# Attention, Fourier mixing and MLP on one core: value loads moved to SyncE and first-weight work moved back in the first batch

## The chip, the cores and the metric

One core of a Trainium2 chip. The metric is the device time of one launch in microseconds; lower is better.

## What is computed

For 4 batches of 576 tokens, 8 heads of 64 (512 features), in fp32:

```python
out_up    = repeat(sm_attn(mean4(q), mean4(k), mean4(v)), 4)       # attention over 144 pooled tokens
out_local = softmax(scale * q @ k.T where |i - j| < 4) @ v         # banded attention
x  = heads_to_features(out_up + out_local)                         # [4, 576, 512]
u  = x + real(fft(fft(x, axis=1), axis=2))
un = (u - mean(u)) / sqrt(var(u) + 1e-6)                           # over the 512 features
x  = u + relu(un @ w_ch1) @ w_ch2                                  # w_ch1 512 x 2048, w_ch2 2048 x 512
gate = sigmoid(causal 5-tap convolution of x along the tokens)
out  = (gate * (x @ w_val)) @ w_out
```

## The kernel before, in words

Each engine runs its own instruction stream, written out by hand; semaphores join them. A step of the outer loop works on the MLP, gate and projections of batch m while the attention, the spectrum and the normalisation of batch m + 1 are fitted between its matmuls. Batch 0 has nothing to be fitted into: `step(0, None)` on every engine is the opening, and only it is touched by the change.

The opening has 13 units per batch: 8 heads of pooled attention (units 0 to 7) and 5 local tiles of two 64-token windows each (units 8 to 12). In step s (a loop of its own on each engine) TensorE makes the scores of unit s, ScalarE the exponential of unit s - 1 and the copy of the transposed probabilities of unit s - 3 (`unit_probT`), VectorE the row maxima, the scaling and so on. TensorE's local scores (`unit_scores`, L479 and L486) wait for the queries and keys of their tile, its value matmuls (`unit_av`, L543 and L550) for the values.

Two queues load. SyncE (`attend_loads`) issues pooled inputs, constants, then the windows: `window(b, t, "qk")` is 3 loads (L427, L429 twice), `window(b, t, "v")` 8 loads (`value_parts`, L433). A window waits until the tile buffer it reuses is read; tiles 2 and 3 have value buffers of their own in the opening. ScalarE issues, between its unit steps, the values of tiles 2 and 3 (`first_value_loads`, L884, 16 loads, steps 2 to 5) and the weights (`WEIGHT_LOADS`: chunks 0 to 3 are w_ch1, 4 to 7 w_ch2, 1 MB each, 8 the Fourier tables).

The weights are split into two 16-bit halves with a common scale. ScalarE squares 8 chunks of each (`weight_square`, L900, into row sums), TensorE adds these over the partitions (`weight_sum`, L642), VectorE turns the sum into a scale by five small operations (`weight_scale`, L1117 to L1126). Then for w_ch1 ScalarE writes the high half of a chunk (`weight_high`, L892) and VectorE the low half (`weight_low`, L1138); `weight_high(c)` waits for low half c - 2. For w_ch2 GpSimd does both (`second_weights`, L1373 to L1379); the first chunk of it stands before its mirrored sums. Dictionaries say at which step each piece stands (`SQUARES`, `W1_HIGH`, `W1_LOW`, and `W1_AT` for the first weight sum and scale).

After the units: each fold (`fold` on VectorE, L1058 to L1074, with one operation on GpSimd, `fold_even`, L1326) makes even and odd parts of a row group, TensorE transforms along the sequence (`mix_seq_first`, L590 and L592; its last five groups stand behind `weight_sum(1)`) and ScalarE copies the spectrum (L828). VectorE's folds stand at its steps 15, 16 and 17. Then for three row groups j: feature transform (`mix_feat`, L635), ScalarE's copy (`odd_part`, L835), VectorE's `combine` with the forward sum (L1084, L1085, L319, L320), the mirrored sum on GpSimd (`mix_rev`, L319 and L320), `statistics` (L1095, L1100), `inv_std` on GpSimd (L1339, L1341), `normalise` on VectorE (L1109), transposes on TensorE (L646), and copies into 16-bit halves (`un_columns` on ScalarE, L844; `columns` on VectorE, L1156). The first MLP matmul (L563) waits for all of these.

Of the kernel before, what the change touches and what calls it, by code (L numbers as in the profile page):

```python
# [37 lines left out]
ROWS = [128, 128, HS - 256]  # L38
# [3 lines left out]
WCH = KD * F // WCW  # L42
# [9 lines left out]
def opening(b):  # L52

    return isinstance(b, int) and b == 0


def fused_kernel(nc, qk_pool, v_pool, qk_win, v_win, w_ch1, w_ch2, w_val, w_out, taps,
# [10 lines left out]
    with ctx:  # L68
        def sb(name, shape, dt=fp32):
            return ctx.enter_context(nc.sbuf_tensor(name, shape, dt))  # L70

        def sem(name):
            return ctx.enter_context(nc.semaphore(name))
# [53 lines left out]
        stats = sb("stats", [128, 6, 6])  # L127
        mv = sb("mv", [128, 3, 2, 2])
        rstd = sb("rstd", [128, 3, 2])
        un = [prob_or_un[:, DM * i:DM * (i + 1)] for i in range(4)]  # L130

        xT = sb("xT", [128, KD, TAPS - 1 + N])
# [80 lines left out]
        bn_done = sem("bn_done")  # L213
        var_eps = sem("var_eps")
        rstd_done = sem("rstd_done")
        un_done = sem("un_done")
        uT_ps = sem("uT_ps")
        unT_ps = sem("unT_ps")
# [24 lines left out]

        POOLING = {3: 2, 5: 3}
        POOLING_FIRST = {1: 1, 3: 2, 5: 3}
        WEIGHT_LOADS = {2: [0], 3: [1], 4: [2], 5: [3], 7: [4], 8: [5], 11: [8, 6], 12: [7]}
        SQUARES = {5: [0, 1], 6: [2, 3], 7: [4, 5], 8: [6, 7], 13: [8], 14: [9, 10], 15: [11], 16: [12, 13]}
        W1_HIGH = {10: [0, 1], 11: [2, 3], 12: [4], 13: [5], 14: [6], 15: [7]}
        FIRST_VALUES = {2: (2, 0), 3: (2, 1), 4: (3, 0), 5: (3, 1)}
        W1_LOW = {11: [0, 1], 12: [2, 3], 13: [4], 14: [5], 15: [6], 16: [7]}  # L250
        SEQ_AT, FEAT_AT = 24, 29
        W1_AT = 9
        TILE_ORDER = [0, 3, 1, 4, 2, 5]
        FOLD_AFTER = [2, 3, 4]
        CONSTS = 6 * 16
# [97 lines left out]
        @block.sync  # L353
        def _(sp):
            def load_pair(b, k):

                free = b * 4 + k - 1 if k >= 2 else b * 4
                if later(free):
                    sp.wait_ge(qk_pooled, free)
                    sp.sem_inc(passed, 1)  # L360
                if k == 0 and later(b):
                    sp.wait_ge(spec, 5 * b)
                    sp.sem_inc(passed, 1)
                if k == 1 and later(b):
                    sp.wait_ge(mixed_o, 3 * b)
                    sp.sem_inc(passed, 1)
                sp.dma_start(raw[k % 2][:], qk_pool[b, k]).then_inc(ld_raw[k % 2], 16)

            def load_v(b, k):
                if later(b):  # L370
                    sp.wait_ge(uT_ps if k == 0 else unT_ps, 6 * b)
                    sp.sem_inc(passed, 1)
                sp.dma_start(raw_values(b, k), v_pool[b, k]).then_inc(ld_vraw[k], 16)

            def attend_loads(b):
                load_pair(b, 0)
                load_pair(b, 1)
                if opening(b):
                    sp.dma_start(id_sb[:], ident).then_inc(ld_id, 16)
                if later(b):  # L380
                    load_v(b, 1)
                load_v(b, 0)
                if opening(b):
                    load_v(b, 1)
                    sp.dma_start(idb_sb[:], identb).then_inc(ld_const, 16)
                    for r in range(4):
                        c = 32 * (r % 2)
                        sp.dma_start(mask_sb[32 * r:32 * r + 32, :, :], mask[32 * r:32 * r + 32, :, c:c + LK]).then_inc(ld_const, 16)
                    sp.dma_start(cw[:], taps).then_inc(ld_const, 16)
                load_pair(b, 2)  # L390
                load_pair(b, 3)

                if not later(b):
                    sp.wait_ge(zeroed, 6)
                    sp.sem_inc(passed, 1)
                window(b, 0, "qk")
                window(b, 1, "qk")
                window(b, 0, "v")
                if opening(b):
                    window(b, 2, "qk")  # L400
                    window(b, 1, "v")
                    window(b, 3, "qk")
                    window(b, 4, "qk")
                    window(b, 4, "v")
                else:
                    window(b, 1, "v")
                    window(b, 2, "qk")
                    window(b, 3, "qk")
                    window(b, 2, "v")
                    window(b, 4, "qk")  # L410
                    window(b, 3, "v")
                    window(b, 4, "v")

            def window(b, t, what):

                done = b * NU + UD + t - 1 if t >= 2 else b * NU
                if opening(b):
                    done = (UD + 1 if t == 4 else 0) if what == "v" else (0, 0, 0, UD + 1, UD + 2)[t]
                if later(done):
                    sp.wait_ge(scores if what == "qk" else av_done, done)  # L420
                    sp.sem_inc(passed, 1)
                if what == "qk":
                    q_tile, k_tile, landed, _ = keys(b, t)
                    if opening(b) and t == 2:
                        sp.wait_ge(zeroed, 7)
                        sp.sem_inc(passed, 1)
                    sp.dma_start(q_tile, qk_win[b, t, :, :, 0:128]).then_inc(landed, 16)  # L427
                    for j in range(2):
                        sp.dma_start(k_tile[D * j:D * j + D, :, j, :], qk_win[b, t, D * j:D * j + D, :, 128:128 + 2 * WK]).then_inc(landed, 16)  # L429
                else:  # L430
                    for j in range(2):
                        for dst, src in value_parts(b, t, j):
                            sp.dma_start(dst, src).then_inc(values(b, t)[1], 16)  # L433


            attend_loads(0)
            with sp.Fori(0, B - 1) as it:
                attend_loads(it + 1)

            sp.wait_ge(st_out[0], (B * 4 + 1) * 16)  # L440
            sp.wait_ge(st_out[1], (B * 4 + 1) * 16)
# [344 lines left out]
        def _(act):  # L786
# [68 lines left out]
            def un_columns(b, i):  # L855
                act.wait_ge(unT_ps, 6 * b + i + 1)
                columns(column_banks(b, i)[1], unT[:, 0], i).then_inc(unT_hi, 1)

            def load_weights(c):

                if c < KD:
# [12 lines left out]
                elif c < 2 * KD + 3:  # L874
# [1 line left out]
                    if c == 2 * KD + 1:  # L876
                        act.wait_ge(w1_split, WCH)
                    act.dma_start(w, dram.rearrange("(k p) f -> p k f", p=128)).then_inc(ld_wvo, 16)

            def first_value_loads(t, j):  # L880

                act.wait_ge(zeroed, 6)
                for dst, src in value_parts(0, t, j):
                    act.dma_start(dst, src).then_inc(ld_v_first[t - 2], 16)  # L884

            def weight_high(c):

# [29 lines left out]
            def step(b, m):  # L917
                for s in range(SLOTS if m is not None else S0 + NU + LAG_AV):
                    if m is None:
                        if s in FIRST_VALUES:  # L920
                            first_value_loads(*FIRST_VALUES[s])
                        for c in WEIGHT_LOADS.get(s, []):
                            load_weights(c)
                    if m is not None:
# [28 lines left out]
                    if m is not None and s == CONV_AT[-1] + 1:  # L953
                        gate_e(m, 0)
                if m is None:
                    for c in range(WCH + 6, 2 * WCH):
                        weight_square(c)
                    for g in range(5):
                        spectrum(b, g)
# [3 lines left out]
                    load_weights(2 * KD + 1)  # L963
                    for i in range(6):
                        u_columns(b, i, m)
                        un_columns(b, i)
                else:
                    if b is not None:
# [24 lines left out]
        def _(dve):  # L993
# [199 lines left out]
            def step(b, m):  # L1193
# [4 lines left out]
                for s in range(SLOTS if m is not None else S0 + NU + LAG_AV + 4):  # L1198
# [41 lines left out]
                    if m is None:  # L1240
                        if s == W1_AT:
                            weight_scale(0)
                        for c in W1_LOW.get(s, []):
                            weight_low(c)
                if m is None:
                    nc.vector.memset(xT[:, :, 0:TAPS - 1], 0.0)
                    weight_scale(1)
                    combine(b, 0)
                    statistics(b, 0)
                    combine(b, 1)  # L1250
                    normalise(b, 0)
                    statistics(b, 1)
                    combine(b, 2)
                    normalise(b, 1)
                    columns(b, 0)
                    statistics(b, 2)
                    columns(b, 1)
                    normalise(b, 2)
                    for i in range(2, 6):
                        columns(b, i)  # L1260
                elif b is None:
# [44 lines left out]
        def _(pool):  # L1306
# [28 lines left out]
            def inv_std(b, j):  # L1335
                pool.wait_ge(bn_done, 3 * b + j + 1)
                r = ROWS[j]
                pool.sem_inc(passed, 1)
                nc.gpsimd.tensor_scalar(rstd[0:r, j, :], mv[0:r, j, :, 1], 1e-6, None, ALU.add).then_inc(var_eps, 1)  # L1339
                pool.wait_ge(var_eps, 3 * b + j + 1)  # L1340
                pt(rstd[0:r, j, :], rstd[0:r, j, :], mhalf[0:r, :], ALU.pow).then_inc(rstd_done, 1)  # L1341

            def step(b):
                if later(b):
# [8 lines left out]
                    pool.wait_ge(w_scale, 2)  # L1353
                    second_weights(0)
                for j in range(3):
                    mix_rev(b, j)
                    inv_std(b, j)
                if opening(b):
                    second_weights(1)
# [133 lines left out]
```

## Time and profile before

| | us |
|---|---|
| three runs | 770.13, 776.55, 775.72 (median 775.72) |
| profiled execution | 773.44 |
| its span, first to last instruction | 771.7 |
| TensorE busy | 714.0 (93%) |
| VectorE busy | 386.6 (50%) |
| ScalarE busy | 193.6 (25%) |
| GpSimd busy | 152.3 (20%) |
| mean granted clock of TensorE | 0.986 |

The profile is of one execution. Busy time is the union of an engine's instructions; issuing a DMA is not counted. In rows PE is TensorE, DVE VectorE, ACT ScalarE, POOL GpSimd, SP SyncE; a q behind the name means the engine's sequencer, which issues DMAs. Times are from the start of the span. The granted clock is 1.00 at 2.4 GHz and 0.50 at 1.2 GHz.

### The profile page before, as it was taken

How to read it: one execution, taken by the hardware profiler on the slowest of the kernel's cores; microseconds unless marked ns; L12 is line 12 of the kernel's file. 1: busy time of each engine (PE TensorE's matmuls, PEld its weight loads, DVE VectorE, ACT ScalarE, POOL GpSimd, SP SyncE). 2: the span in 40 equal slices, each digit the busy share in tenths (PEclk: the TensorE clock that was granted, in tenths of full speed). 3: DMA queues.
4: the chain of work that ended last, by engine and by line, in shares of the span. 5: the costliest groups of instructions: out<-in, count | busy, mean ns of one | idle time of the engine just before them, and what ended most of it. 6: DMA issues, size and time to landing. Idle time of an engine off the chain costs nothing.

```text
span 771.7 us, 14781 instructions
## 1 busy us (share of the span) xinstructions
PE 714.0 (93%) x5960; PEld 537.8 (70%) x5960; DVE 386.6 (50%) x925; ACT 193.6 (25%) x417; POOL 152.3 (20%) x131
## 2 busy tenths in 40 slices
PE   2579949999999998999999999999999999999998
PEld 1444536877767776777777777777777777777776
DVE  4456585554554862543553882543553861123452
ACT  1545522322212132222212122222212122111201
POOL 8001677991101311000101311000101300000000
PEclk9999978999999999999999999999999999999999
DMA  9994138022000137022000127022000000000001
GB/s 263 296 254 103 58 112 197 19 66 64 11 1 32 39 91 176 3 59 66 15 1 31 35 67 204 3 59 63 18 1 1 1 32 31 1 1 2 1 18 44
DMA packets 42246, 48.96 MB, mean 63 GB/s; under 512 B 4803, under 2 KB 35846, under 8 KB 41094
## 3 DMA queue, kind: packets, MB, share of 16 engines
q1 hardware_dynamic: 32608, 31.06, 16.1%
q10 hardware_dynamic: 9574, 16.99, 7.2%
q8 instruction: 47, 0.77, 0.5%
q14 instruction: 17, 0.14, 0.1%
HBM read 43.32 MB, written 4.72 MB: 62 GB/s over the span
## 4 chain that ended last, share of the span: by engine, by line
PE 76%; DVE 7%; DMA 5%; SPq 5%; POOL 4%; issue 2%; ACT 1%; ACTq 0%; POOLq 0%; DVEq 0%
PE P L563 23%; PE Y L580 22%; PE P L696 4%; PE Y L685 4%; PE A L592 3%; PE Y L696 3%; SPq L429 2%; SPq L433 2%; DMA kl<-qk_win 2%; PE A L550 2%; DMA out<-ot 2%; PE A L543 2%; PE A L533 2%; DVE prob_or_un L1109 2%; PE A L646 1%
## 5 line engine op out<-in xcount | busy, mean ns | idle before, releaser
L580 PE MATMUL Y<-hT,w 128*128 128x288 f16 x1536 | 215.2, 286 | 0.0
L563 PE MATMUL P<-unT,w_wv 128*128 128x288 f16 x1536 | 210.8, 288 | 4.3 <-DVE hT L1144 3.5
L1144 DVE SCALAR_TENSOR_TENSOR hT<-P,hT 128x288 f16<-128x288 f32 x128 | 58.3, 457 | 250.8 <-ACT hT L820 250.3
L563 PEld LDWEIGHTS P<-unT,w_wv 128*128 128x128 f16 x1536 | 149.4, 99 | 48.6 <-issue 6.9
L580 PEld LDWEIGHTS Y<-hT,w 128*128 128x128 f16 x1536 | 145.7, 98 | 42.2 <-issue 5.9
L820 ACT ACTIVATE hT<-P 128x288 f16<-128x288 f32 x128 | 52.4, 411 | 214.9 <-PE P L563 213.3
L1180 DVE SCALAR_TENSOR_TENSOR gate<-xT,cw,gate 128x288 f32<-128x288 f32 x128 | 68.5, 535 | 4.5
L791 ACT ACTIVATE prob_or_un<-prob_or_un 73x288 f32<-73x288 f32 (+1 forms) x52 | 23.3, 448 | 90.0 <-DVE prob_or_un L1017 86.4
L1315 POOL MEMSET x<- 1x512 f32 x4 | 2.1, 517 | 210.1 <-ACT x L809 210.1
L319 POOL TENSOR_TENSOR x<-x,fb 128x256 f32<-128x256 f32 (+1 forms) x12 | 12.1, 1005 | 105.5 <-DVE fb L1085 105.5
L696 PE MATMUL P<-shared,wo 128*128 128x288 f32 x128 | 32.1, 409 | 0.7 <-DVE shared L1190 0.5
L696 PE MATMUL Y<-shared,wo 128*128 128x288 f32 x128 | 32.1, 409 | 0.5 <-DVE shared L1190 0.5
L685 PE MATMUL P<-xT,w_wv 128*128 128x288 f32 x128 | 32.5, 408 | 0.0
L685 PE MATMUL Y<-xT,w_wv 128*128 128x288 f32 x128 | 32.0, 408 | 0.0
L696 PEld LDWEIGHTS P<-shared,wo 128*128 128x128 f32 x128 | 24.0, 190 | 8.2 <-DVE shared L1190 1.9
L696 PEld LDWEIGHTS Y<-shared,wo 128*128 128x128 f32 x128 | 24.0, 190 | 7.4 <-DVE shared L1190 1.0
L685 PEld LDWEIGHTS Y<-xT,w_wv 128*128 128x128 f32 x128 | 24.1, 190 | 6.5
L685 PEld LDWEIGHTS P<-xT,w_wv 128*128 128x128 f32 x128 | 23.8, 190 | 6.7 <-DVE shared L1190 0.6
L1326 POOL TENSOR_TENSOR fa<-x 128x512 f32<-128x512 f32 (+1 forms) x12 | 18.2, 1519 | 48.1 <-ACT x L812 23.3
L592 PE MATMUL A<-sdft,pair_or_folded 128*128 128x289 f32 (+3 forms) x84 | 27.6, 452 | 0.0
L1011 DVE TENSOR_REDUCE mx<-A 73x2 f32<-73x288 f32 (+1 forms) x39 | 17.9, 459 | 14.9 <-PE A L486 9.2
L1109 DVE TENSOR_SCALAR prob_or_un<-x,mv,rstd 128x512 f32<-128x512 f32 (+2 forms) x24 | 21.1, 916 | 7.2 <-POOL rstd L1341 7.2
(167 smaller groups left out, 840.0 us busy)
## 6 DMA issues: line engine op xcount, KB each, us to landing
kl<-qk_win SPq DMA_DIRECT2D x38, 140.0 KB, 7.0
ql<-qk_win SPq DMA_DIRECT2D x19, 256.0 KB, 5.9
vl<-v_win SPq DMA_DIRECT2D x72, 65.0 KB
pair_or_folded<-qk_pool SPq DMA_DIRECT2D x8, 580.0 KB, 5.8
pair_or_spectrum<-qk_pool SPq DMA_DIRECT2D x8, 580.0 KB, 6.2
out<-ot ACTq DMA_DIRECT2D x32, 144.0 KB, 1.8
w_wv<-w_ch ACTq DMA_DIRECT2D x4, 1024.0 KB, 11.1
w<-w_ch ACTq DMA_DIRECT2D x4, 1024.0 KB, 11.2
```

Source lines behind the costliest of these rows:

```text
L563: last = mm(P[s % 2][:, 0:HN], w1s(k, f, wt), unT[:, ut, k, ha * HN:(ha + 1) * HN], start=k == 0 and wt + ut == 0, stop=k == KD - 1 and wt ...
L580: last = mm(Y[d][:, 0:HN], w2s(f, d, wt), hT[s % 3][:, ht, :], start=f == 0 and wt + ht == 0, stop=f == KF - 1 and wt == 1)
L592: last = mm(bank[0:m, 0:HS], src[0:ROWS[i], i, lo:lo + m], sdft[0:ROWS[i], i, c, :], start=i == 0, stop=i == 2)
L685: last = mm(bank[:, 0:HN], wv[:, k, d * 128:(d + 1) * 128], xT[:, k, TAPS - 1 + ha * HN:TAPS - 1 + (ha + 1) * HN], start=k == 0, stop=k == ...
L696: last = mm(bank[:, 0:HN], wo[:, k, d * 128:(d + 1) * 128], gv[:, k, :], start=k == 0, stop=k == KD - 1)
L791: nc.scalar.activation(p, p, ACT.Exp, scale=(1 / 16 if u < UD else 1) * D ** -0.5).then_inc(exped, 1)
L820: nc.scalar.activation(hT[s % 3][:, 0, :], P[s % 2][:, 0:HN], ACT.Relu).then_inc(hid_hi, 1)
L1011: nc.vector.tensor_reduce(mx[0:r, u % 2, 0:g], S, axis=AX.X, op=ALU.max).then_inc(row_max, 1)
L1109: nc.vector.tensor_scalar(un[(2 * j + h) % 4][0:r, :], x[0:r, j + 3 * h, :], mv[0:r, j, h, 0:1], rstd[0:r, j, h:h + 1], ALU.subtract, ALU. ...
L1144: nc.vector.scalar_tensor_tensor(out=hT[s % 3][:, 1, :], in0=P[s % 2][:, 0:HN], scalar=0.0, in1=hT[s % 3][:, 0, :], op0=ALU.max, op1=ALU.s ...
L1180: nc.vector.scalar_tensor_tensor(out=g, in0=xs, scalar=cw[:, d, k:k + 1], in1=g, op0=ALU.mult, op1=ALU.add).then_inc(tap_done, 1)
L1326: pt(fa[0:r, :], x[0:r, i, :], x[0:r, 3 + i, :], ALU.add).then_inc(fold_a, 1)
```

## The change

All of it is in the opening. SyncE issues the values of tiles 2 and 3 itself, in the order of the tiles; ScalarE's `first_value_loads` goes. Weight loads start a step later and are spread to step 13. The squares of w_ch1 are made in steps 9 to 13, the first weight sum and scale stand at step 14, high halves at 14 to 16 and after the steps, low halves at 14, 15 and after the steps, and all squares of w_ch2 after the steps. VectorE makes the first mirrored sum instead of GpSimd. ScalarE normalises, by `Identity` with scale `rstd` and bias `shift` = -mean x rstd, which GpSimd computes with two more small operations; VectorE's `normalise` goes from the opening.

```diff
-        WEIGHT_LOADS = {2: [0], 3: [1], 4: [2], 5: [3], 7: [4], 8: [5], 11: [8, 6], 12: [7]}
-        SQUARES = {5: [0, 1], 6: [2, 3], 7: [4, 5], 8: [6, 7], 13: [8], 14: [9, 10], 15: [11], 16: [12, 13]}
-        W1_HIGH = {10: [0, 1], 11: [2, 3], 12: [4], 13: [5], 14: [6], 15: [7]}
-        FIRST_VALUES = {2: (2, 0), 3: (2, 1), 4: (3, 0), 5: (3, 1)}
-        W1_LOW = {11: [0, 1], 12: [2, 3], 13: [4], 14: [5], 15: [6], 16: [7]}
+        WEIGHT_LOADS = {3: [0], 4: [1], 5: [2], 6: [3], 9: [4], 10: [5], 12: [8, 6], 13: [7]}
+        SQUARES = {9: [0], 10: [1], 11: [2, 3], 12: [4, 5], 13: [6, 7]}
+        W1_HIGH = {14: [0, 1], 15: [2, 3], 16: [4, 5]}
+        W1_LOW = {14: [0, 1], 15: [2, 3]}
-        W1_AT = 9
+        W1_AT = 14
...
                     window(b, 1, "v")
+                    window(b, 2, "v")
                     window(b, 3, "qk")
+                    window(b, 3, "v")
                     window(b, 4, "qk")
...
+            def normalise_first(j):
+
+                act.wait_ge(shift_done, j + 1)
+                for h in range(2):
+                    r = XROWS[j + 3 * h]
+                    if j == 0 and h == 0:
+                        act.wait_ge(transposed, NU)
+                    if j == 2:
+                        act.wait_ge(unT_ps, h + 1)
+                    nc.scalar.activation(un[(2 * j + h) % 4][0:r, :], x[0:r, j + 3 * h, :], ACT.Identity, bias=shift[0:r, j, h:h + 1],
+                                         scale=rstd[0:r, j, h:h + 1]).then_inc(un_done, 1)
...
                 if m is None:
-                    for c in range(WCH + 6, 2 * WCH):
+                    for c in range(6, WCH):
+                        weight_high(c)
+                    for c in range(WCH, 2 * WCH):
                         weight_square(c)
...
                     for i in range(6):
                         u_columns(b, i, m)
+                        if i % 2 == 0:
+                            normalise_first(i // 2)
                         un_columns(b, i)
...
                 if m is None:
+                    for c in range(4, WCH):
+                        weight_low(c)
                     nc.vector.memset(xT[:, :, 0:TAPS - 1], 0.0)
                     weight_scale(1)
                     combine(b, 0)
+                    add_mixed(tt, 3, ROWS[0], fb, fa).then_inc(u_rev, 1)
                     statistics(b, 0)
                     combine(b, 1)
-                    normalise(b, 0)
                     statistics(b, 1)
+                    columns(b, 0)
                     combine(b, 2)
-                    normalise(b, 1)
-                    columns(b, 0)
+                    columns(b, 1)
                     statistics(b, 2)
-                    columns(b, 1)
-                    normalise(b, 2)
...
+                if opening(b):
+                    nc.gpsimd.tensor_scalar(shift[0:r, j, :], mv[0:r, j, :, 0], -1.0, None, ALU.mult).then_inc(mean_down, 1)
                 pt(rstd[0:r, j, :], rstd[0:r, j, :], mhalf[0:r, :], ALU.pow).then_inc(rstd_done, 1)
+                if opening(b):
+                    pool.wait_ge(mean_down, j + 1)
+                    pool.wait_ge(rstd_done, j + 1)
+                    pt(shift[0:r, j, :], shift[0:r, j, :], rstd[0:r, j, :], ALU.mult).then_inc(shift_done, 1)
...
                 for j in range(3):
-                    mix_rev(b, j)
+                    if later(b) or j > 0:
+                        mix_rev(b, j)
                     inv_std(b, j)
```

## Rows read from the trace of the kernel before

**Rows 1.** Page, slices of the span: DMA

```profile
DMA  9994138022000137022000127022000000000001
```

**Rows 2.** Chain that ended last, in order of time: start us, us, what

```profile
49.55 15.96 DMA kl<-qk_win
...
88.56 0.13 PE Y L642 x2
...
89.75 2.87 POOL w L1373
```

**Rows 3.** SyncE's timeline: start us, us, engine line op tiles, count

```profile
13.44 12.17 SPq L429 DMA_DIRECT2D kl<-qk_win  x2
...
25.65 9.73 SPq L433 DMA_DIRECT2D vl<-v_win  x8
...
37.56 7.50 SPq L433 DMA_DIRECT2D vl<-v_win  x8
...
48.10 2.79 SPq L429 DMA_DIRECT2D kl<-qk_win  x2
...
55.22 5.75 SPq L433 DMA_DIRECT2D vl<-v_win  x8
```

**Rows 4.** Tile kl, 0 to 100 us: its loads, issue to landing

```profile
DMA to landing us min/median/max: 7.0/17.3/25.9
```

**Rows 5.** DMA queues, 25 to 30 us: packets, MB, share

```profile
q10 hardware_dynamic: 310, 1.20, 88.0%
q1 hardware_dynamic: 308, 0.16, 17.2%
```

**Rows 6.** TensorE's timeline; in brackets idle before it and what ended it

```profile
73.74 1.94 PE L550 MATMUL P<-xT,prob_or_un 76*32 76x128 f32 x32
...
90.97 0.65 PE L592 MATMUL Y<-sdft,pair_or_folded 33*128 33x289 f32 x2
...
97.64 0.63 PE L646 MATMUL Y<-id_sb,x 128*128 128x128 f32 x4 [0.36 <-DVE x L320]
...
102.67 1.09 PE L646 MATMUL Y<-id_sb,prob_or_un 128*128 128x128 f32 x4 [4.40 <-DVE prob_or_un L1109]
...
117.32 7.07 PE L563 MATMUL P<-unT,w_wv 128*128 128x288 f16 x36 [0.79 <-DVE unT L1156]
```

**Rows 7.** VectorE's timeline

```profile
79.14 0.68 DVE L1058 TENSOR_TENSOR fb<-x 128x512 f32<-128x512 f32 x1
...
85.61 0.42 DVE L1061 TENSOR_TENSOR fa<-fa 33x255 f32<-33x255 f32 x1 [1.16 <-POOL fa L1326]
...
87.16 0.14 DVE L1074 COPY pair_or_folded<-fb 33x1 f32<-33x1 f32 x1
...
96.21 1.27 DVE L320 TENSOR_TENSOR x<-x,fb 128x256 f32<-128x256 f32 x1
...
111.15 3.08 DVE L1109 TENSOR_SCALAR prob_or_un<-x,mv,rstd 33x512 f32<-33x512 f32 x2 [0.66 <-POOL rstd L1341]
```

**Rows 8.** GpSimd's timeline

```profile
78.16 2.78 POOL L1326 TENSOR_TENSOR fa<-x 128x512 f32<-128x512 f32 x1 [2.29 <-DVE pair_or_folded L1074]
...
98.15 0.81 POOL L320 TENSOR_TENSOR x<-x,fa 128x256 f32<-128x256 f32 x1
```

**Rows 9.** Lines L900, L892, L1138: durations ns min/median/max, first and last start

```profile
L900 ACT ACTIVATE gate<-w x8: 1046/1054/1057, 70.2 to 85.2; 128x1024 f32<-128x1024 f32 x8
...
L900 ACT ACTIVATION_READ_ACCUMULATOR gate<-w x8: 185/187/193, 71.1 to 86.2; 128x1 f32 x8
...
L892 ACT ACTIVATE w_wv<-w_wv,small x8: 1132/1149/1154, 47.1 to 77.7; 128x1024 f16<-128x1024 f32 x8
...
L1138 DVE SCALAR_TENSOR_TENSOR w_wv<-w_wv,small x8: 1268/1277/1280, 53.5 to 82.6; 128x1024 f16<-128x1024 f32 x8
```

**Rows 10.** Windows: us, PE busy (records), granted clock, DMA share, GB/s

```profile
96.00:98.00 2.00, 1.64 (x15) 1.00 0.86 336
...
102.00:104.00 2.00, 1.33 (x7) 0.50 0.67 261
```

More of the change, by code:

```diff
@@ L129, in fused_kernel @@
         rstd = sb("rstd", [128, 3, 2])
+        shift = sb("shift", [128, 3, 2])
         un = [prob_or_un[:, DM * i:DM * (i + 1)] for i in range(4)]
@@ L215, in fused_kernel @@
         rstd_done = sem("rstd_done")
+        mean_down = sem("mean_down")
+        shift_done = sem("shift_done")
         un_done = sem("un_done")
@@ L878, in load_weights @@
                     act.dma_start(w, dram.rearrange("(k p) f -> p k f", p=128)).then_inc(ld_wvo, 16)
[L880 to L884, printed above, removed]
             def weight_high(c):
@@ L919, in step @@
                     if m is None:
-                        if s in FIRST_VALUES:
-                            first_value_loads(*FIRST_VALUES[s])
                         for c in WEIGHT_LOADS.get(s, []):
```

## The prediction, made before the changed kernel was seen running

> **What bounds the kernel now.** I first read the slices of the page: the DMA engines are full from the start to about 60 us and then nearly idle [rows 1], so the opening (batch 0, before its first MLP column block) stands on transfers first and on something else after. The chain of waits says on what. Its last transfer is the second half of the keys of local tile 4, issued at 49.55, landed 15.96 later; then come matmuls, the second weight sum at 88.56, and GpSimd's work on the second weights at 89.75 [rows 2]. The timeline of SyncE shows 8 value loads taking 5.75 us where nothing holds them (0.72 each, last row), and longer where the queue is full: 12.17 for two key loads, 9.73 and 7.50 for eight value loads, 2.79 for two key loads [rows 3]. TensorE's timeline gives the milestones: the values of local unit 11 end at 75.68, the last sequence matmuls at about 91.6, the first normalised transposes start at 102.67, and the MLP starts at 117.32 [rows 6]. From there on the program is the same in both kernels and TensorE never idles long; I take every microsecond at 117.32 as one of the total. The profiled execution took 773.44 us (span 771.7); the median of the runs shown is 775.72, 2.3 above it.
>
> **Part 1, the loads.** ScalarE loses 16 value loads, SyncE gains them ahead of the keys of tile 4: 16 x 0.72 = 11.5 us of issuing [rows 3]. Against this stand stalls of a full queue: 9.73 and 7.50 against 5.75 are 5.7 us, 2.79 against about 1.4 for two key loads is 1.4, together 7.1. They should go, because the same packets come over a longer time. The stall of the two key loads at 13.44 (about 10.8) I leave: it falls beside the first weight loads, which come as early as before (the first even some 2 us earlier, since ScalarE issues no values before it). So the last key load is issued at 49.55 + 11.5 - 7.1 = 54.0. Key loads landed after 7.0 at the least [rows 4] and 15.96 at this place; midway, 11.6, gives 65.6: no change against 65.51. Bounds: 61.0 and 70.0. What ScalarE wins (its 16 issues, and 8 squares that held probabilities back) only lets units 8 and 9 start earlier; units 10 to 12 wait for keys, so I cost it at nothing, hidden by the transfers. If that cover is gone, it is the early case below.
>
> Is the move of loads free? By the Trainium skill ("DMA: Bandwidth & Descriptors", "Issuing engines are not separate DMA queues") all issuing engines share the same 16 DMA engines, and a second issuer only saves issue time, which is usually small beside the transfer. In this case the row of 5.75 us for eight loads speaks against "small". By the page's rule the keys would be issued earlier, not later; the first rival works that out from rows.
>
> **Part 2, the first weights come after the units.** The weight sum now stands in TensorE's order at step 14, behind the values of unit 11, which end at 75.68 [rows 6]. Then it goes by turns:
> - sum 0.13, scale chain 1.06 (end of the second sum, 88.69, to 89.75 [rows 2]): scale at 76.87
> - high half 0 on ScalarE 1.15, then low halves 0 and 1 on VectorE 1.26 each [rows 9]: 80.55
> - fold 0, which stands behind them: 0.68 for the difference and 1.69 for the rest (85.61 to 87.30) [rows 7]: 82.9. Before, the difference of fold 1 already started at 79.14 [rows 7]
> - low halves 2 and 3, 2.5, and the difference 0.68: 86.1. GpSimd's half of fold 1 runs beside this, 2.78 from 82.95 [rows 8], and is hidden (stretched further by VectorE, up to 87.4). Rest 1.69: 87.8
> - fold 2: GpSimd 2.78, rest 1.69: 92.3. Before: 87.30 [rows 7]
> - only now low half 4, 1.26; high half 6 waits for it, 1.15; low half 5; high half 7 waits for that: 95.95
> - eight squares of the second weights, which stand behind high half 7 on ScalarE, each 1.05 and a read of the sum that adds 0.13 of its 0.19 [rows 9] (two start 1.18 apart), 9.4: 105.4
> - second weight sum 0.13: 105.5, before 88.69. That is +16.9.
> Queued behind the waiting squares are the five copies of the spectrum, on TensorE the last five spectrum groups, and with them everything to 117.32. Before, the same squares ran between ScalarE's unit steps, hidden by the key transfers. Bounds of this part: 15 (the folds lose their contention) to 20 (GpSimd's halves stretched twice). ScalarE also copies the last probabilities only after high halves 0 and 1, at 79.2, so unit 12 ends about 1 us later; fold 2 wants it by 87.8, so this is hidden.
>
> **Part 3, TensorE's clock.** It now sits idle from some 93 to 105. After such gaps the granted clock was 0.50, not 1.00 [rows 10], and the same four transposes took 1.09 instead of 0.63 [rows 6]. The last spectrum groups, 2.9 us (88.7 to 91.6), would take some 5.4: +2.5, between 0 (the clock stays) and +4 (the feature matmuls too).
>
> **Part 4, the first mirrored sum and the normalising.** GpSimd no longer does the sum behind its second weights, begun at 89.75 [rows 2]; before, the second half of that sum ended at 98.96 [rows 8], while VectorE had done its own by 97.48 [rows 7]. On VectorE it costs about 0.7, so it ends at 98.2, 0.8 earlier. GpSimd then has two more small operations (about 0.5), and ScalarE normalises a tile in about 0.55 (half of a 1024-wide square [rows 9]), which needs no turn behind VectorE's second combination (I give this 0.6): the first transposes come 0.9 earlier. At the end VectorE's last two normalisations, 3.08 [rows 7], become 1.1 on ScalarE: -1.9. The columns of the first tiles no longer wait behind normalising: -0.8. Between, the chain over GpSimd's second and third mirrored sums and its inverse deviation stays. Together -3.6; bounds -6 (all VectorE time freed counts) and -1 (ScalarE in order holds its own columns back).
>
> **Sum:** 0 + 16.9 + 2.5 - 3.6 = +15.8: 773.44 + 15.8 = 789.2, and 791.5 if counted from the median. I take 790. All bounds at once would give 778 and 801; this case has 782 to 799.
>
> **Rivals.**
> 1. Early keys. For it: in 25 to 30 us the window queue moved 308 packets and the weight queue 310 [rows 5], one for one, though the weights' are far longer; two of the four w_ch2 loads now come later. If issue time does not count (the rule above), the last key load goes out at 49.55 - 7.1 = 42.4, lands 11.6 later at 54.0, 11.5 earlier than before: 789.2 - 11.5 = 777.7 from the profiled time, some 779 as a run: not slower by more than 1%. It decides once the keys of tile 4 land before 57.5 (8.0 of the 15.8 gained back), and below 49.7 the change would win. Against it: rows 3, each issue takes SyncE 0.7, and even without any stall the keys would be issued at 14.8 + 41 x 0.7 = 43.5 and land no sooner than 50.5 [rows 4].
> 2. Late keys. The stalls stay, since each queue still holds as many packets: issue at 61.0, 16 more to landing: 77, 11.5 later than before: 801. Against it: the queue fills only when issuing outruns the transfers, and now it issues for 11.5 us longer.
> 3. The change gives back more than I think: the weight work isn't in the way, because ScalarE's squares fall into its wait for the folds, and the tail gains its full 6: 773.44 + 16.9 - 9.4 - 6 + 2.5 = 777.4. It needs the squares to overtake high half 6, which the order on ScalarE forbids.
>
> By the skill (same page, "Queues, rings and completion order") each DMA engine takes the queues in turn, a packet at a time. The trace agrees, by its 308 against 310; it gives no time of its own beyond rival 1.
>
> **Chances.** Forecast 0.77, early keys 0.09, late keys 0.11, rival 3 0.03. The early and third cases make up the time within 1% of before (about 0.09) and a little below (0.02); more than 1% (what a measurement here can tell) slower: 0.89. Range 780 to 799: it leaves out most of late keys and half of early keys.
>
> **What would show it.** Right: in the profile of the changed kernel the second weight sum near 105, behind eight squares in a row on ScalarE with TensorE idle some 12 us before it, a granted clock of 0.50 after; the third fold near 92; the MLP start near 133; keys of tile 4 landing near 65; everything after shifted whole. Wrong: a weight sum before 95, keys landing before 58 or after 72, or a tail from the second weight sum to the MLP start longer than the 28.6 us of before.

## The result, and the profile after

The changed kernel takes 788.56 us (median of 6, 785.81 to 789.53) against 773.55 (median of 6, 770.13 to 776.55): 1.019 times as long, 95% interval 1.016 to 1.022, or 15.0 us more. The forecast was 790, slower. The profiled execution has a span of 786.2 against 771.7, +14.5. Lines of `kernel.py` are up to 19 higher than before (L429 is L433, L592 is L596, L900 is L910, L1138 is L1150).

SyncE's timeline of the changed kernel answers to [rows 3]:

```profile
12.84 3.17 SPq L431 DMA_DIRECT2D ql<-qk_win  x1
16.05 6.35 SPq L433 DMA_DIRECT2D kl<-qk_win  x2
22.44 6.80 SPq L437 DMA_DIRECT2D vl<-v_win  x8
...
37.09 6.11 SPq L437 DMA_DIRECT2D unT<-v_win  x8
43.32 0.59 SPq L431 DMA_DIRECT2D ql<-qk_win  x1
43.96 1.28 SPq L433 DMA_DIRECT2D kl<-qk_win  x2
45.28 6.78 SPq L437 DMA_DIRECT2D xT<-v_win  x8
52.17 0.59 SPq L431 DMA_DIRECT2D ql<-qk_win  x1
52.81 1.28 SPq L433 DMA_DIRECT2D kl<-qk_win  x2
```

The 16 moved issues (into unT and xT, 6.11 and 6.78) stand ahead of the last keys, and most of the stalls are gone: eight values take 6.8 where they took 9.73 (5.75 where nothing holds them), and the two key loads at 16.05 still take 6.35.

The chain that ended last of the changed kernel, by start, length and what (left out are the steps between):

```profile
53.48 10.12 DMA kl<-qk_win
...
73.76 0.54 PE A L646 x2
...
75.29 1.16 ACT w_wv L902
76.47 1.07 DVE w_wv L1150
77.68 1.28 DVE w_wv L1150
78.95 0.60 DVE fb L1070
...
82.27 2.29 DVE w_wv L1150
84.56 0.60 DVE fb L1070
...
90.38 2.40 DVE w_wv L1150 x2
92.83 1.03 issue
93.86 1.14 ACT gate L910 x2
...
102.28 1.16 ACT gate L910 x2
103.48 0.59 PE Y L646 x2
```

It answers to [rows 2] and reads as Part 2 of the prediction: first weight sum, a high half, two low halves, then a fold, again low halves and a fold, and behind the third fold two more low halves and the squares one after another. Before, none of the lines for squares and low halves stood in this chain.

TensorE's timeline of the changed kernel, against [rows 6]:

```profile
63.73 0.41 PE L483 MATMUL Y<-mask_sb,idb_sb 128*128 128x304 bf16 x1 [5.39 <-DMA kl<-qk_win]
...
103.48 0.59 PE L646 MATMUL Y<-small 128*128 128x8 f32 x2 [10.14 <-ACT gate L910]
104.01 2.29 PE L596 MATMUL A<-sdft,pair_or_folded 33*128 33x289 f32 x4
106.23 1.17 PE L594 MATMUL P<-sdft,pair_or_folded 33*32 33x289 f32 x2
...
119.61 0.63 PE L650 MATMUL Y<-id_sb,prob_or_un 128*128 128x128 f32 x4 [3.12 <-ACT prob_or_un L872]
...
130.90 6.54 PE L567 MATMUL P<-unT,w_wv 128*128 128x288 f16 x36 [0.79 <-DVE unT L1168]
```

TensorE idles 10.14 us for the squares. The MLP starts at 130.90 instead of 117.32, +13.58. The span's other 0.9 comes later and is not explained; one thing seen there is a stretch of the steady part, 312 to 316 us, where TensorE's granted clock dropped for a moment, which no stretch of 4 us of the kernel before shows between 124 and 768 us:

```profile
312.00:316.00 4.00, 4.00 (x22) 0.57 0.44 121
316.00:320.00 4.00, 4.00 (x41) 1.00 0.16 43
```

Cut at three events, the way to the MLP is

| kernel | scores of unit 12 start | second weight sum | MLP starts | span | ratio to before (95% interval) |
|---|---|---|---|---|---|
| before | 65.65 | 88.40 | 117.32 | 771.7 | |
| changed | 63.73 | 103.48 | 130.90 | 786.2 | 1.019 (1.016 to 1.022) |
| changed, old weight work | 60.91 | 84.18 | 108.93 | 764.2 | 0.995 (0.993 to 0.997) |
| before, new weight work | 64.70 | 101.02 | 131.85 | 787.0 | 1.023 (1.018 to 1.029) |
| before, new sum and normalising | 64.11 | 87.59 | 113.10 | 767.5 | 0.996 (0.994 to 0.998) |
| before, new loads | 60.97 | 83.85 | 112.78 | 770.7 | 0.995 (0.991 to 0.998) |
| changed, squares first | 65.41 | 95.83 | 122.39 | 776.0 | 1.007 (1.004 to 1.010) |
| changed, tables later | 58.59 | 95.59 | 122.86 | 776.5 | 1.011 (1.008 to 1.014) |
| changed, 22 added matmuls | 65.20 | 106.47 | 131.91 | 784.9 | 1.015 (1.009 to 1.022) |
| changed, 16 added matmuls | 63.86 | 103.61 | 130.02 | 784.1 | 1.016 (1.010 to 1.022) |
| keys first | 60.02 | 83.32 | 108.81 | 764.2 | 0.989 (0.986 to 0.992) |
| keys first, tables later | 57.37 | 81.87 | 107.96 | 763.3 | 0.989 (0.986 to 0.993) |

The kernels after the second row are the experiments below. The times of events and the spans are of single profiled executions; the ratios are over repeated runs. The steady parts differ by a few us (the new loads alone start the MLP 4.54 us earlier and end 1.0 earlier), and so does the opening: the changed kernel and its two versions with added matmuls are the same up to the units, yet unit 12 starts at 63.73, 65.20 and 63.86. A difference of 1.5 us in that column is within this scatter.

### The profile page after: what moved, and what is told of

Read it like the earlier page. It is cut to its first block, busy times and chain, and to the rows that moved or that the text cites. A ratio compares the mean times of both kernels' runs of the same rounds, so it can differ in the third digit from the quotient of the medians.

```text
span 786.2 us, 14790 instructions
## 1 busy us (share of the span) xinstructions
PE 717.0 (91%) x5960; PEld 538.1 (68%) x5960; DVE 378.6 (48%) x921; ACT 199.1 (25%) x423; POOL 148.6 (19%) x135
## 4 chain that ended last, share of the span: by engine, by line
PE 74%; DVE 8%; SPq 5%; DMA 5%; POOL 3%; issue 3%; ACT 2%; ACTq 0%; POOLq 0%; DVEq 0%
PE P L567 23%; PE Y L584 22%; PE P L700 4%; PE Y L689 4%; SPq L437 3%; PE A L596 3%; PE Y L700 3%; PE A L554 2%; DMA out<-ot 2%; PE A L547 2%; PE A L537 2%; SPq L433 1%; PE A L650 1%; DMA kl<-qk_win 1%; PE A L490 1%
## 5 line engine op out<-in xcount | busy, mean ns | idle before, releaser
L1192 DVE SCALAR_TENSOR_TENSOR gate<-xT,cw,gate 128x288 f32<-128x288 f32 x128 | 66.4, 519 | 4.5
L795 ACT ACTIVATE prob_or_un<-prob_or_un 73x288 f32<-73x288 f32 (+1 forms) x52 | 23.3, 448 | 96.8 <-DVE prob_or_un L1029 96.6
L596 PE MATMUL A<-sdft,pair_or_folded 128*128 128x289 f32 (+3 forms) x84 | 28.7, 466 | 4.6 <-DVE pair_or_folded L1086 4.6
L321 POOL TENSOR_TENSOR x<-x,fb 128x256 f32<-128x256 f32 (+1 forms) x11 | 9.9, 904 | 105.5 <-DVE fb L1097 105.5
L1338 POOL TENSOR_TENSOR fa<-x 128x512 f32<-128x512 f32 (+1 forms) x12 | 16.6, 1382 | 54.7 <-ACT x L816 23.3
L1392 POOL TENSOR_SCALAR w<-w,small 128x1024 f32<-128x1024 f32 x8 | 22.8, 2847 | 16.5 <-DVE small L1138 16.5
```

The costliest lines, as they stand in the source:

```text
L596: last = mm(bank[0:m, 0:HS], src[0:ROWS[i], i, lo:lo + m], sdft[0:ROWS[i], i, c, :], start=i == 0, stop=i == 2)
L795: nc.scalar.activation(p, p, ACT.Exp, scale=(1 / 16 if u < UD else 1) * D ** -0.5).then_inc(exped, 1)
L1192: nc.vector.scalar_tensor_tensor(out=g, in0=xs, scalar=cw[:, d, k:k + 1], in1=g, op0=ALU.mult, op1=ALU.add).then_inc(tap_done, 1)
L1392: nc.gpsimd.tensor_scalar(w, w, wscale[:, 1:2], None, ALU.mult).then_inc(w_scaled, 1)
```

## Experiments

Theory: the place of the weight work costs the 15 us and more, and the moved loads and the new normalising hide part of it. Rivals: the loads on SyncE, or the normalising on ScalarE, cost it.

**The change without its weight work.**

```diff
-        SQUARES = {9: [0], 10: [1], 11: [2, 3], 12: [4, 5], 13: [6, 7]}
-        W1_HIGH = {14: [0, 1], 15: [2, 3], 16: [4, 5]}
-        W1_LOW = {14: [0, 1], 15: [2, 3]}
-        W1_AT = 14
+        SQUARES = {5: [0, 1], 6: [2, 3], 7: [4, 5], 8: [6, 7], 13: [8], 14: [9, 10], 15: [11], 16: [12, 13]}
+        W1_HIGH = {10: [0, 1], 11: [2, 3], 12: [4], 13: [5], 14: [6], 15: [7]}
+        W1_LOW = {11: [0, 1], 12: [2, 3], 13: [4], 14: [5], 15: [6], 16: [7]}
+        W1_AT = 9
...
```

(and the loops behind the steps as before)

> The changed kernel with the weight work (squares, weight sum, high and low halves) back where it stood before; the moved loads, the first mirrored sum on VectorE and the normalising on ScalarE stay. If the place of the weight work is the whole cost, the second weight sum falls from 103.5 to 86.5 to 88.5 us, the MLP starts at 113.5 to 116 (130.9 in the changed kernel, 117.3 before) and the run is 2 to 4 us faster than before: 769.5 to 772. Rival (the 16 loads on SyncE or the normalising cost it): the run stays near 788.

Measured: 766.37 us, second weight sum at 84.18, MLP start at 108.93. All three lie below what was expected, by 2 to 5 us, part of it because the keys came earlier still (unit 12 at 60.91 instead of 63.73); the rival falls. Unit 12's scores and the second weight sum, in TensorE's timeline:

```profile
60.91 0.41 PE L483 MATMUL Y<-mask_sb,idb_sb 128*128 128x304 bf16 x1 [1.22 <-DMA kl<-qk_win]
...
84.18 0.28 PE L646 MATMUL Y<-small 128*128 128x8 f32 x2
```

**The weight work alone,** the same dictionaries and loops put into the kernel before.

> The kernel before with only the weight work moved back as in the change. If that is the cost: second weight sum at 104 to 106, MLP start 17 to 20 us later than before (134 to 137), run 790 to 793, so slower than the whole change, since it has none of its gains. Rival (the loads or the normalising cost it): 773 to 776.

Measured: 788.69 us, MLP start at 131.85, that is 14.53 later than before. All three (sum, MLP start, run) lie below the expected ranges, and it is not slower than the whole change, as was expected, but as slow (1.023 against 1.019, the intervals overlap). The rival falls: the weight work alone costs the 15 us. TensorE waits for the squares again:

```profile
101.02 0.59 PE L642 MATMUL Y<-small 128*128 128x8 f32 x2 [9.72 <-ACT gate L900]
```

The weight sum came 3 us earlier than expected. From unit 12's scores to the first weight sum it took 6.74 us (64.70 to 71.44) against 9.96 in the changed kernel (63.73 to 73.69), and the granted clock of this stretch is 1.00 where the changed kernel has 0.50 (windows of TensorE, first this kernel, then the changed one):

```profile
62.00:74.00 12.00, 9.74 (x153) 1.00 0.27 79
```

```profile
60.00:70.00 10.00, 6.27 (x72) 0.50 0.50 130
```

**The first mirrored sum and the normalising alone,** in the kernel before:

```diff
+                    add_mixed(tt, 3, ROWS[0], fb, fa).then_inc(u_rev, 1)
...
-                    normalise(b, 0)
...
-                    normalise(b, 1)
...
-                    normalise(b, 2)
...
                         u_columns(b, i, m)
+                        if i % 2 == 0:
+                            normalise_first(i // 2)
...
```

(and GpSimd's part of it as in the change)

> The kernel before with only the first mirrored sum on VectorE and the normalising on ScalarE. My sum gave this part -3.6; the changed kernel's stretch from weight sum to MLP start was 27.4 against 28.8 with a slow clock in it. Expected: second weight sum unchanged at 88.6, MLP start at 113.5 to 115, run 770 to 772. Rival (it gains nothing because GpSimd's chain of two mirrored sums and the inverse deviation sets the pace): MLP start 117, run 773.5.

Measured: 769.45 us, MLP start at 113.10. From the weight sum to the MLP start it takes 25.51 where it took 28.92, -3.4 (the prediction had -3.6). The rival falls. The weight sum (87.59), the MLP start and the run came 0.4 to 1.0 below the expected times: unit 12 started 1.54 earlier, though nothing ahead of it was changed, and the last key load took 10.8 us to land where the same load took 15.96 before.

**The loads alone,** in the kernel before:

```diff
-        WEIGHT_LOADS = {2: [0], 3: [1], 4: [2], 5: [3], 7: [4], 8: [5], 11: [8, 6], 12: [7]}
-        FIRST_VALUES = {2: (2, 0), 3: (2, 1), 4: (3, 0), 5: (3, 1)}
+        WEIGHT_LOADS = {3: [0], 4: [1], 5: [2], 6: [3], 9: [4], 10: [5], 12: [8, 6], 13: [7]}
...
                     window(b, 1, "v")
+                    window(b, 2, "v")
                     window(b, 3, "qk")
+                    window(b, 3, "v")
```

> The kernel before with only the loads of the change (values of tiles 2 and 3 on SyncE, weight loads later). In the changed kernel the keys of tile 4 landed at 63.6 instead of 65.5. Expected: keys at 63 to 65.5, MLP start 0 to 2 us earlier, run 771.5 to 773.5. Rival (issuing 16 more loads on SyncE costs time of its own, 11.5 us, partly regained only because ScalarE was free of squares): keys at 68 or later, run 776 or more.

Measured: 769.69 us; unit 12 starts at 60.97, MLP at 112.78, 4.54 earlier. The rival falls. That is better than expected, and better than within the change, where unit 12 starts only 1.92 earlier. The run with later tables, below, asks why.

**Squares ahead of the last high halves,** the rest as changed:

```diff
-        SQUARES = {9: [0], 10: [1], 11: [2, 3], 12: [4, 5], 13: [6, 7]}
+        SQUARES = {9: [0], 10: [1], 11: [2, 3], 12: [4, 5], 13: [6, 7], 14: [8, 9], 15: [10, 11], 16: [12, 13]}
...
-                    for c in range(6, WCH):
-                        weight_high(c)
-                    for c in range(WCH, 2 * WCH):
+                    for c in range(WCH + 6, 2 * WCH):
                         weight_square(c)
+                    for c in range(6, WCH):
+                        weight_high(c)
```

> The changed kernel with the eight squares of the second weights at steps 14 to 16 and ahead of the last two high halves, everything else as changed (first weight sum still at step 14). Theory: the stretch from the scores of unit 12 to the second weight sum (40.0 us in the changed kernel, 22.7 before) has two parts, folds behind low halves, and high halves 6 and 7 with eight squares behind the third fold (13.1 us from 90.4 to 103.5). This takes out the second: squares done near 90, second weight sum at 91 to 94, MLP start at 118 to 121, run 776 to 779. Rival (what counts is the late first weight sum, and the squares only fill its time): weight sum stays over 100.

Measured: 777.59 us, as expected; second weight sum at 95.83 and MLP start at 122.39, 1.8 and 1.4 later than the latest expected, but unit 12 itself began 1.7 later than in the changed kernel. From unit 12 to the sum it takes 30.4 instead of 39.75 (before: 22.75). So of the 17.0 us of lengthening, 9.3 were the eight squares behind the last high halves, and 7.7 are the folds behind the low halves and what is left. The clock does not blur this pair: from unit 12's scores to the first weight sum both take 9.96. The rival falls.

**Matmuls to keep TensorE busy,** ahead of the second weight sum in the changed kernel; they compute nothing that is used:

```diff
+                for _ in range(22):
+                    mm(Y[0][:, 0:HS], id_sb[:], sdft[:, 0, 0, :], start=True, stop=True)
                 weight_sum(1)
```

> The changed kernel with 22 added fp32 matmuls of 289 columns into a free bank, results unused, ahead of the second weight sum, where TensorE idles for 10 us. If the slow clock after that idle time costs what I put down for it: a granted clock of 1.00 at the weight sum, the five groups in 2.9 instead of 5.6 us, MLP start 2 to 4 us earlier (127 to 129), run 784.5 to 787. Rival (the clock in the tail is set by the tail's own gaps): MLP start unchanged at 131, or later if the added matmuls run past 103.5.

Measured: 784.56 us from two runs only. The MLP started at 131.91, not at 127 to 129: the added matmuls ran past the squares (unit 12 was 1.5 later here as well), so the sum came at 106.47, which is what the rival allowed for. But from there to the MLP it took 25.4 instead of 27.4. The five groups took 3.0 us (106.68 to 109.69). TensorE's timeline up to them:

```profile
95.76 10.87 PE L624 MATMUL Y<-sdft,id_sb 128*128 128x289 f32 x44
106.47 0.28 PE L648 MATMUL Y<-small 128*128 128x8 f32 x2
106.68 1.24 PE L596 MATMUL A<-sdft,pair_or_folded 33*128 33x289 f32 x4
```

**The same with 16.**

> As the run with 22 added matmuls, with 16, so that they end before the eighth square (7.8 us from about 94). Theory: clock at 1.00 when the weight sum comes (103.5 to 105), five groups in 2.9 us, feature transforms in 3.8 instead of 5.8, weight sum to MLP start 25 to 25.5 us instead of 27.4; run 2 us below the changed kernel's median, 786.5. Rival (they gain nothing net since the clock falls again in the tail): weight sum to MLP start 27.4.

Measured: 786.13 us (4 runs), 2.4 below the changed kernel's median, but the intervals of the ratios overlap. The matmuls ended at 101.43, TensorE idled 2.19, and the clock fell in the middle of the first group:

```profile
103.00:105.00 2.00, 1.39 (x6) 0.92 0.00 0
105.00:107.00 2.00, 2.00 (x5) 0.50 0.00 0
```

The stretch from sum to MLP took 26.4, between the two, so the expectation of 25 to 25.5 was missed. The five groups took 4.9 us (103.93 to 108.84), the feature transforms 6.4, most of it at 0.50. With 22 they took 3.0 and 3.7 at 1.00, in the changed kernel 5.6 and 5.8. So the slow clock costs the five groups about the 2.5 us that were put down for them. Added work that reached up to the sum kept the clock at 1.00; with a gap of 2.19 us behind it the clock fell inside the first group.

**Fourier tables and last chunks one step later,** in the changed kernel:

```diff
-        WEIGHT_LOADS = {3: [0], 4: [1], 5: [2], 6: [3], 9: [4], 10: [5], 12: [8, 6], 13: [7]}
+        WEIGHT_LOADS = {3: [0], 4: [1], 5: [2], 6: [3], 9: [4], 10: [5], 13: [8, 6], 14: [7]}
```

> The changed kernel with the load of the Fourier tables and of weight chunk 6 one step later, and chunk 7 one step later. In the changed kernel they are issued at 46 to 50 us and 10.1 us lie between the issue of the last keys (53.5) and their landing; in the two kernels whose squares hold ScalarE back they are issued at 53 to 58 and the keys land after 7. Theory (transfers on ScalarE's queue delay the keys packet by packet): keys of tile 4 land at 60.5 to 61.5 instead of 63.6, everything behind 2 to 3 us earlier, MLP start 128 to 129. Rival (the landing is set by SyncE's own queue): keys at 63.6 again.

Measured: 780.34 us, MLP start at 122.86, 8 us earlier than in the changed kernel; 2 to 3 were expected, and the keys not before 60.5. The direction was right, the size was not. The queues from 53 to 58 us, first of the changed kernel, then of this one (queue, packets, MB, share):

```profile
q10 hardware_dynamic: 586, 1.05, 70.4%
q1 hardware_dynamic: 753, 0.46, 39.8%
```

```profile
q1 hardware_dynamic: 1266, 0.71, 60.0%
q10 hardware_dynamic: 1, 0.01, 0.7%
```

With ScalarE's queue (q10) empty, SyncE's moved 1266 packets instead of 753 in the same time. The two key loads, issued at nearly the same time in both, landed after (kl, issue to landing, in the changed kernel and in this one):

```profile
DMA to landing us min/median/max: 7.6/8.9/10.1
```

```profile
DMA to landing us min/median/max: 3.5/3.5/3.6
```

The rival falls. Keys are no longer late at all: unit 12's scores follow unit 10's transposes without idle time.

```profile
58.59 0.46 PE L483 MATMUL Y<-mask_sb,idb_sb 128*128 128x304 bf16 x1
```

Of the 8.0 us, 5.1 are this; 2.8 are the stretch from unit 12 to the second weight sum (37.0 instead of 39.75). Of these, 2.5 lie ahead of the first weight sum (7.43 us behind unit 12's scores instead of 9.96), where TensorE had a granted clock of 1.00 from 61 to 70 us:

```profile
61.00:70.00 9.00, 5.71 (x81) 1.00 0.80 277
```

**Keys first:** the change with the old weight work and another order on SyncE. The values of tiles 2 and 3 are wanted only behind unit 12's scores.

```diff
-                    window(b, 2, "v")
                     window(b, 3, "qk")
-                    window(b, 3, "v")
                     window(b, 4, "qk")
+                    window(b, 2, "v")
+                    window(b, 3, "v")
                     window(b, 4, "v")
```

> A version meant to beat both: the weight work where it was before, loads and normalising as changed, but SyncE issues the keys of tiles 3 and 4 ahead of the values of tiles 2 and 3, which TensorE needs only after the scores of unit 12. With 16 fewer issues of 0.7 us ahead the last keys are issued near 43 and land at 50 to 55 instead of 60.9. Expected: scores of unit 12 at 51 to 56, then the values of tiles 2, 3 and 4 (landing at 58 to 65) are late next; second weight sum at 79 to 83, MLP start at 103.5 to 108, run 762 to 766. Rival (values or the last weight chunk take over whole): second weight sum stays at 84, run 766.4.

Measured: 765.07 us, 0.989 of before (0.986 to 0.992). The keys are in time: the last two are issued from 42.08 to 44.15 (SyncE's timeline) and land 8.3 and 10.1 later.

```profile
42.08 2.07 SPq L433 DMA_DIRECT2D kl<-qk_win  x2
```

But unit 12 starts at 60.02, not at 51 to 56, and the weight sum (83.32) and the MLP start (108.81) lie just above their ranges. TensorE now goes from unit to unit without a wait for transfers. Its timeline:

```profile
52.29 1.07 PE L518 MATMUL Y<-id_sb,prob_or_un 128*76 128x128 f32 x4
53.16 0.46 PE L483 MATMUL Y<-mask_sb,idb_sb 128*128 128x304 bf16 x1
...
57.51 1.71 PE L554 MATMUL P<-vl,prob_or_un 76*32 76x128 f32 x32 [1.79 <-ACT prob_or_un L803]
59.15 1.07 PE L518 MATMUL Y<-id_sb,prob_or_un 128*76 128x128 f32 x4
60.02 0.46 PE L483 MATMUL Y<-mask_sb,idb_sb 128*128 128x304 bf16 x1
```

From one unit to the next are 6.9 us, 1.8 of it a wait for ScalarE; the granted clock is 0.50 from 47 to 53 us and 0.74 from 53 to 60. What is late next is the chain of units, and not, as expected, the values. Against the change with the old weight work and the old order the gain is small: 765.07 against 766.37, the intervals (0.986 to 0.992 and 0.993 to 0.997) only just apart, and the profiled MLP starts (108.81 and 108.93) and spans (764.2 both) do not show it.

**The same with tables later.**

> The version with the keys first, and with the loads of the Fourier tables and chunk 6 at step 13 and chunk 7 at step 14. In the version before this one unit 11's values waited 1.8 us for ScalarE, which had high halves and these issues (3.5 us) ahead of the probabilities. Expected if ScalarE's order held unit 12 back: its scores at 58 to 59 instead of 60.0, second weight sum at 82 to 83 (the last chunk must land by 74), MLP start near 108, run 763.5 to 765. Rival (TensorE at the slow clock needs 6.5 us a unit and sets the pace; or the last squares wait for chunk 7): scores at 60, run 765 or more.

Measured: 764.25 us, 0.989 (0.986 to 0.993), not to be told apart from the version before it. Unit 12 starts at 57.37, earlier even than expected, so ScalarE's order did hold it; but the wait only moved, since the issues now stand ahead of the next copy of probabilities:

```profile
62.88 1.93 PE L554 MATMUL P<-unT,prob_or_un 76*32 76x128 f32 x32 [3.49 <-ACT prob_or_un L803]
```

## Why the prediction was right

By its own steps:

- **Loads.** The last key load was to be issued at 54.0 and was at 53.48, by two misses that cancel: the first stall, which was to stay, fell from about 10.8 to 7.6 (3.17 and 6.35 less the 1.9 of three unhindered loads), but the first eight values still took 6.80 instead of 5.75, and the moved sixteen 12.9 instead of 11.5. That a full queue makes the stalls is an assumption of the prediction; the rows show only how long they are. Landing was put at 65.6 from a midway 11.6; it was 63.60, after 10.12. Here luck helped: the midpoint stood for no mechanism, and the same loads in the changed kernel with the old weight work landed 6.7 to 7.0 after issue, with tables later 3.5. The term was within its bounds, but the prediction left out what moves it: what ScalarE's queue carries in these microseconds. By the Trainium skill ("DMA: Bandwidth & Descriptors", "Queues, rings and completion order") a DMA engine takes the queues in turn, packet by packet. The rows above are in keeping with it (753 packets beside 586 of the other queue, 1266 beside 1).
- **Issue time.** Rival 1, at 777.7, needed issue time not to count. The two groups of eight loads of 65 and 12 KB took 6.11 and 6.78 us of issuing; the keys behind them could not be early. Putting the keys ahead of them had them issued by 44.15 instead of 54.1, which shows the term directly. The Trainium skill ("DMA: Bandwidth & Descriptors", "Issuing engines are not separate DMA queues") says that issue time is usually small beside the transfer; in this case it was not.
- **Cost of an earlier ScalarE: nothing.** The part that was named held: the pooled units ran ahead (unit 8 at 32.8 instead of 38.9) and waited for keys. But the term was not nothing. ScalarE ahead of time also issued the tables and chunk 6 at 46 to 50 us, in front of the last keys, and issuing them later brought unit 12 forward by 5.1. It is one reason why the single parts (+14.5 - 4.5 - 4.2 = +5.8) fall 7.8 short of the change (+13.6). Of the 7.8, 5.3 lie ahead of unit 12's scores (-1.0, -1.5 and -4.7 alone, -1.9 together), though scatter of about 1.5 is in each. The other 2.6 lie between these and the second weight sum (+13.6, +0.7 and +0.1 alone, +17.0 together), where the weight work alone had the higher clock.
- **Weight work.** Second weight sum forecast at 105.5 with keys at 65.6. It came at 103.48 with keys 2 earlier, and the stretch grew by 17.0 (22.75 to 39.75) where 16.9 was forecast (its own steps add up to 16.8). The steps between were met one by one: high half 0 ends at 76.45 (forecast 78.0, with keys 2 later), the folds end at 81.15, 86.8 and 90.4 (82.9, 87.8, 92.3), squares start at 93.86 (95.95). The squares-first run shows that more than half of it is the squares' turn behind the third fold.
- **Clock.** +2.5 was forecast. The five groups took 5.6 us (104.01 to 109.62) instead of 3.0: +2.6. In the run with 22 matmuls the stretch from sum to MLP was 2.0 shorter.
- **Sum and normalising.** -3.6 forecast, -3.4 measured alone, and -4.2 between the two kernels with new loads and old weight work (24.75 against 28.93). One size was off: I took 0.55 us for a tile on ScalarE, and it is 0.81:

```profile
L872 ACT ACTIVATE prob_or_un<-x,shift,rstd x6: 797/807/814, 118.7 to 128.3; 128x512 f32<-128x512 f32 x4, 33x512 f32<-33x512 f32 x1, 32x512 f32<-32x512 f32 x1
```

By the Trainium skill ("ScalarE: Activation LUTs", "What ACT_TABLE_LOAD costs") an activation has a fixed part, and each scale or bias that is read per partition adds some 93 ns; an estimate from its figures is 0.80 for this shape. The trace agrees. It cost little here: in the chain that ended last, normalising stands once (0.82 at 127.55), and otherwise GpSimd's inverse deviation, shift and mirrored sums do.

In the end -1.9 for the keys, +17.0 for the weights and -1.5 for the tail (+2.6 for the clock in it, so some -4.1 for its work) give +13.6 at the MLP, 2.2 less than forecast, 1.9 of it the keys. Rival 2 and rival 3 fell with the same rows. The chances of a slower kernel add up to 0.88 in the prediction, not 0.89.

## What to carry to other kernels

Work that fills an engine's waits for transfers may be free only there. Moved behind the last transfer, the eight squares cost 9.3 us here, all of their 9.4, and the rest of the moved work, above all the low halves ahead of the folds, another 7.7. So walk the order of each engine from the last transfer on, and add up what stands there. And when an engine that also issues transfers is freed, look at what it now issues early, and whose data that is put in front of.

## What the runs showed that I had not expected

- The same key load, issued at about the same time, landed 10.1, 7.0 or 3.5 us after issue when the other queue's tables and weights were issued from 46, 53 or 57 us on. Between the first and the last of these nothing else was changed; the middle one has the old weight work too. The order is not strict: the versions with the tables at 46.4, 47.4 and 49.7 landed after 8.9, 11.0 and 11.1.
- The column of granted clock was no guide to the units of the kernel before. Its record there starts only at 84.9 us, and windows ahead of that print 1.00, so its mean of 0.986 says nothing of the units (the record of the changed kernel reaches back to about 36 us). Four transposes of the same shape took 1.07 us both there and in the changed kernel at a recorded 0.50 (TensorE's windows and timeline of the kernel before, then the timeline of the changed one):

```profile
66.00:76.00 10.00, 10.00 (x107) 1.00 0.02 4
...
71.04 1.07 PE L514 MATMUL Y<-id_sb,prob_or_un 128*76 128x128 f32 x4
```

```profile
69.12 1.07 PE L518 MATMUL Y<-id_sb,prob_or_un 128*76 128x128 f32 x4
```

With the keys first the same four took 0.63 at 63.95 us, where 1.00 is recorded. So by their durations the local units before ran at the slow clock too; the record does not reach there.

- The level of the clock in the units differs between kernels of nearly equal work there: 1.00 for 10 us and more from about 61 us on in the kernel with the weight work alone, and in those with the normalising alone, the tables later, and the keys first; 0.50 in the changed kernel. With the first weight sum at step 14 the higher level went with a stretch from unit 12 to the second sum that is some 3 us shorter (36.3 and 37.0 against 39.75), with the old weight work with none (23.5 and 23.3 against 23.3). What decides the level was not tried, so the 3 us that go with it are not shown to be the change's own.
